# Attention over inducing points with two expert layers: the stacked weights of a chunk put in place by VectorE squares and DMA

**Profile.** How to read it: one execution, slowest core, us unless ns; L and a number is a source line. 1 busy time by engine, 2 the same in 40 slices (tenths; PEclk the granted TensorE clock), 3 DMA queues, 4 the chain that set the end, 5 groups by cost and what they waited for, 6 DMA issues and landing times.

```text
span 995.0 us, 13754 instructions
## 1 busy us (share of the span) xinstructions
PE 974.9 (98%) x4651; PEld 786.8 (79%) x4651; DVE 621.6 (62%) x1136; ACT 674.2 (68%) x1314; POOL 30.7 (3%) x42
## 2 busy tenths in 40 slices
PE   7798999999999999999999999999999999999998
PEld 4556888888888888888888888888888888888887
DVE  2278666666666666666666666666666675675654
ACT  3356777676676776766766766767767667667676
POOL 0092000000000000000000000000000000000000
PEclk9799999999999999999999999999999999999999
DMA  9900000000000000000000000000000000000000
GB/s 206 304 1 1 1 11 1 11 11 1 11 11 0 11 11 0 11 11 0 11 11 0 11 11 0 11 11 0 11 11 0 11 11 0 11 11 1 12 11 15
DMA packets 31924, 19.36 MB, mean 19 GB/s; under 512 B 26307, under 2 KB 30659, under 8 KB 30779
## 3 DMA queue, kind: packets, MB, share of 16 engines
q1 hardware_dynamic: 31899, 19.03, 7.5%
HBM read 12.63 MB, written 6.39 MB: 19 GB/s over the span
## 4 chain that ended last, share of the span: by engine, by line
PE 93%; DMA 3%; DVE 2%; SPq 1%; issue 0%; ACT 0%; DVEq 0%
PE ps L556 9%; PE ps L602 9%; PE ps L627 9%; PE ps L555 9%; PE ps L604 9%; PE ps L603 9%; PE ps L626 9%; PE ps L625 9%; PE ps L554 9%; PE ps L572 9%; DMA x_blk<-x_blocks 3%; PE ps L531 1%; DVE relu_lo L837 1%; PE ps L560 1%; SPq L313 1%; PE ps L432 0%
## 5 line engine op out<-in xcount | busy, mean ns | idle before, releaser
L868 DVE TENSOR_TENSOR gelu_lo<-gelu,gelu_hi 128x512 fp32r<-128x512 f32 (+1 forms) x400 | 271.3, 678 | 314.2 <-ACT gelu_hi L723 311.7
L722 ACT ACTIVATE gelu<-ps 128x512 f32<-128x512 f32 (+1 forms) x400 | 236.0, 590 | 262.1 <-PE ps L627 260.6
L837 DVE SCALAR_TENSOR_TENSOR relu_lo<-ps,relu_hi 128x512 fp32r<-128x512 f32 (+1 forms) x400 | 268.2, 671 | 10.1 <-ACT relu_hi L703 10.1
L703 ACT ACTIVATE relu_hi<-ps 128x512 fp32r<-128x512 f32 (+1 forms) x400 | 237.6, 594 | 9.6 <-PE ps L572 7.7
L723 ACT ACTIVATE gelu_hi<-ps 128x512 fp32r<-128x512 f32 (+1 forms) x400 | 232.8, 582 | 0.0
L554 PE MATMUL ps<-relu_lo,w_out_hi 128*128 128x512 f32 (+1 forms) x400 | 157.7, 394 | 2.7 <-DVE relu_lo L837 2.7
L556 PE MATMUL ps<-relu_hi,w_out_hi 128*128 128x512 f32 (+1 forms) x400 | 157.7, 394 | 0.0
L555 PE MATMUL ps<-relu_hi,w_out_lo 128*128 128x512 f32 (+1 forms) x400 | 155.8, 389 | 0.0
L572 PE MATMUL ps<-a_stack,g_stack 128*128 128x512 f32 (+1 forms) x400 | 155.6, 389 | 0.0
L602 PE MATMUL ps<-gelu_lo,w_out_hi 128*128 128x512 f32 (+1 forms) x399 | 154.7, 388 | 0.0
L627 PE MATMUL ps<-y_hi,w_in_hi 128*128 128x512 f32 (+1 forms) x400 | 154.6, 387 | 0.0
(11 more groups left out here) (95 smaller groups left out, 576.0 us busy)
## 6 DMA issues: line engine op xcount, KB each, us to landing
x_blk<-x_blocks SPq DMA_DIRECT2D x4, 960.0 KB, 15.9
w_out_sb<-w_out SPq DMA_DIRECT2D x2, 1024.0 KB, 28.9
w_in_sb<-w_in SPq DMA_DIRECT2D x2, 1024.0 KB, 30.2
x_blk<-x_blocks SPq DMA_DIRECT2D x8, 240.0 KB, 5.8
w_in_blk<-w_in_blocks SPq DMA_DIRECT2D x1, 1024.0 KB, 31.6
x_t<-x_transposed SPq DMA_DIRECT2D x1, 960.0 KB, 23.0
out_chunks<-out_sb SPq DMA_DIRECT2D x3, 240.0 KB, 2.7
out_chunks<-out_sb SPq DMA_DIRECT2D x3, 224.0 KB, 2.6
```

What stands on the lines that cost most here:

```text
L837: nc.vector.scalar_tensor_tensor(out=relu_lo[:, p % DEPTH, 0:n], in0=ps[:, h1_bank(i, p), 0:n], scalar=0.0, in1=relu_hi[:, p % DEPTH, 0:n] ...
L868: nc.vector.tensor_tensor(gelu_lo[:, f % DEPTH, 0:n], gelu[:, f % DEPTH, 0:n], gelu_hi[:, f % DEPTH, 0:n].bitcast(fp32), ALU.subtract).the ...
```

**Old kernel.**

- median of 3 runs: 995.94 us (995.73 to 996.66)
- the profiled execution's own time: 997.15 us
- its span: 995.0 us
- granted TensorE clock: 0.993 of full speed
- TensorE busy: 974.9 us (98%), 4651 matmuls
- TensorE weight loads: 786.8 us (79%)
- VectorE busy: 621.6 us (62%)
- ScalarE busy: 674.2 us (68%)
- DMA: 19.36 MB, 31924 packets
- chain that ended last: TensorE 93%, DMA 3%, VectorE 2%

**Task.**

```python
# x: (1, 12480, 128), inducing: (32, 128); all fp32
def mab(q, kv):
    s = (q @ kv.T) / sqrt(128)
    a = exp(s - s.max(-1))
    a /= a.sum(-1) + 1e-09
    return a @ kv
h = mab(inducing, x)                 # 32 x 128
x = mab(x, h)                        # 12480 x 128
g = x @ w_in;  x = maximum(0.01 * g, g) @ w_out          # 128 -> 2048 -> 128
g = x @ w_in2; x = (g / (1 + exp(-1.702 * g))) @ w_out2  # 128 -> 2048 -> 128
```

**Change tried.** The weights of chunk 0 are packed and transposed as before. Those of chunks 1 to 24 are rounded once (`a_hi`) and subtracted once (`a_lo`); VectorE's transpose turns each 32 x 32 square of both in place, and 16 DMAs within SBUF (four rows of squares, high and low part, two copies of each; 8 for the last chunk) put the squares in their places in `a_stack`. SyncE issues them between the stores. TensorE's four transposes a chunk and ScalarE's copy of their result are gone.

```diff
--- before.py
+++ after.py
@@ -113,6 +113,10 @@
         inv_mass = sb("inv_mass", [BLOCK, QUARTERS], fp32)
         a_norm = sb("a_norm", [BLOCK, 128], fp32)
         pack = sb("pack", [BLOCK, QUARTERS, 4, M], fp32)
+        a_hi = sb("a_hi", [BLOCK, 128], fp32)
+        a_lo = sb("a_lo", [BLOCK, 128], fp32)
+        a_hi_turned = sb("a_hi_turned", [BLOCK, 128], fp32)
+        a_lo_turned = sb("a_lo_turned", [BLOCK, 128], fp32)
 
 
         early = ExitStack()
@@ -190,6 +194,8 @@
         prep_steps = sem("prep_steps")
         pack_hi_ready = sem("pack_hi_ready")
         pack_ready, stack_turned, stack_ready = sem("pack_ready"), sem("stack_turned"), sem("stack_ready")
+        a_hi_ready, a_lo_ready, a_turned = sem("a_hi_ready"), sem("a_lo_ready"), sem("a_turned")
+        stack_loaded = [sem("stack_loaded0"), sem("stack_loaded1")]
         h1_ready, relu_ready, relu_split = sem("h1_ready"), sem("relu_ready"), sem("relu_split")
         h2_ready, gelu_ready, gelu_split = sem("h2_ready"), sem("gelu_ready"), sem("gelu_split")
         y_ready, y_copied, y_hi_ready, y_split = sem("y_ready"), sem("y_copied"), sem("y_hi_ready"), sem("y_split")
@@ -282,6 +288,22 @@
 
         def s2_group(p):
             return p // 2 + 3 if p % 2 == 1 and p // 2 + 3 < len(GROUPS2) else None
+
+        SQUARE = 32
+
+        def squares(chunk):
+
+            return [(first, min(SQUARE, block_rows(chunk) - first)) for first in range(0, block_rows(chunk), SQUARE)]
+
+        def square_rows(chunk):
+            return SQUARE * len(squares(chunk))
+
+        def stack_landed(chunk, half):
+
+            if is_last(chunk):
+                full = 16 * 4 * len(squares(0)) * ((chunk - 1 + half) // 2)
+                return full + 16 * 4 * len(squares(chunk))
+            return (chunk + half) * (16 * 4 * len(squares(0)) // 2)
 
         def step_prepare(i):
 
@@ -324,6 +346,21 @@
             sp.dma_start(w_out2_sb[:, :], w_out2).then_inc(w_out2_loaded, 16)
 
 
+            def load_stack(t):
+
+                sp.wait_ge(a_turned, t)
+                if t >= 2:
+                    sp.wait_ge(y_copied, t - 1)
+                for first, rows in squares(t):
+                    for turned, copies in ((a_hi_turned, (0, 1)), (a_lo_turned, (2, 3))):
+                        held = turned[first:first + SQUARE, :].rearrange("m (q r) -> m q r", q=QUARTERS)
+                        for c in copies:
+                            stack = a_stack[c * M:(c + 1) * M, t % 2, 0:chunk_tokens(t)].bitcast(fp32)
+                            sp.dma_start(stack.rearrange("m (q r) -> m q r", q=QUARTERS)[:, :, first:first + rows],
+                                         held[:, :, 0:rows]).then_inc(stack_loaded[t % 2], 16)
+
+            load_stack(1)
+            load_stack(2)
             for t in range(CHUNKS):
                 sp.wait_ge(out_copied, t + 1)
                 held = out_sb[:, t % 2, 0:chunk_tokens(t)].rearrange("c (q r) -> c q r", q=QUARTERS)
@@ -332,6 +369,8 @@
                     block_out = out_chunks[b, :, :].rearrange("c (q r) -> c q r", q=QUARTERS)
                     sp.dma_start(block_out[:, :, first - b * BLOCK1:end - b * BLOCK1],
                                  held[:, :, first - t * BLOCK:end - t * BLOCK]).then_inc(out_stored[t % 2], 16)
+                if t + 3 < CHUNKS:
+                    load_stack(t + 3)
             for half in range(2):
                 sp.wait_ge(out_stored[half], 16 * sum(len(stores(t)) for t in range(half, CHUNKS, 2)))
 
@@ -522,10 +561,6 @@
             def turn_pack(t, half):
 
                 pe.wait_ge(pack_ready, t + 1)
-                if not isinstance(t, int) or t >= 2:
-                    pe.wait_ge(y_copied, t - 1)
-                if at(t, 1):
-                    pe.wait_ge(shifted, 4)
                 rows = block_rows(t)
                 for q in range(QUARTERS):
                     last = nc.tensor.transpose(ps[:, Y_BANK[half], q * rows:(q + 1) * rows],
@@ -549,6 +584,8 @@
                         y = ps[:, Y_BANK[y_half], 0:n]
                         if at(t, 0) and f % 4 == 0:
                             pe.wait_ge(w1_ready, f // 4 + 1)
+                        if at(t, 1) and f == 0:
+                            pe.wait_ge(shifted, 4)
                         if f == 0 and (not isinstance(t, int) or t >= 2):
                             pe.wait_ge(y_copied, t - 1)
                         nc.tensor.matmul(y, w_tile(w_out1_hi, f), relu_lo[:, f % DEPTH, 0:n], start=(f == 0), stop=False)
@@ -560,8 +597,10 @@
                             nc.tensor.matmul(y, d_stack[:, :], a_stack[:, y_half, 0:n], start=False, stop=True).then_inc(y_ready, 1)
 
                     if exists(i):
-                        if p == 0:
-                            pe.wait_ge(stack_ready, i + 1)
+                        if p == 0 and at(i, 0):
+                            pe.wait_ge(stack_ready, 1)
+                        if p == 0 and not at(i, 0):
+                            pe.wait_ge(stack_loaded[half], stack_landed(i, half))
                         if at(i, 0) and p % 4 == 0:
                             pe.wait_ge(g_split, p // 4 + 1)
                         if at(i, 0) and p == 2:
@@ -626,9 +665,6 @@
                         nc.tensor.matmul(h2, w_tile(w_in2_lo, f), y_hi[:, y_half, 0:n], start=False, stop=False)
                         nc.tensor.matmul(h2, w_tile(w_in2_hi, f), y_hi[:, y_half, 0:n], start=False,
                                          stop=True).then_inc(h2_ready, 1)
-
-                    if p == STEP_STACK and exists(i + 1):
-                        turn_pack(i + 1, 1 - half)
 
             run_iterations(pe, iteration)
 
@@ -721,8 +757,6 @@
                         h2 = ps[:, h2_bank(t, f), 0:n]
                         nc.scalar.activation(gelu[:, f % DEPTH, 0:n], h2, ACT.Gelu_apprx_sigmoid)
                         nc.scalar.activation(gelu_hi[:, f % DEPTH, 0:n], h2, ACT.Gelu_apprx_sigmoid).then_inc(gelu_ready, 1)
-                    if p == STEP_STACK and exists(i + 1):
-                        stack_copy(i + 1, 1 - half)
 
             run_iterations(act, iteration)
 
@@ -806,15 +840,27 @@
                 nc.vector.tensor_tensor(a, e, inv_mass[0:rows, :].rearrange("p (q o) -> p q o", o=1).broadcast_to([rows, QUARTERS, M]),
                                         ALU.mult).then_inc(prep_steps, 1)
                 dve.wait_ge(prep_steps, done + 4)
-                if not isinstance(t, int) or t >= 1:
-                    dve.wait_ge(stack_turned, t)
+                if not at(t, 0):
+                    nc.vector.tensor_copy(a_hi[0:rows, :].bitcast(fp32r), a_norm[0:rows, :]).then_inc(a_hi_ready, 1)
+                    return
                 for s in (0, 1):
                     last = nc.vector.tensor_copy(pack[0:rows, :, s, :].bitcast(fp32r), a)
                 last.then_inc(pack_hi_ready, 1)
 
-            def prepare_lo(t):
-                dve.wait_ge(pack_hi_ready, t + 1)
+            def prepare_lo(t, half):
                 rows = block_rows(t)
+                if not at(t, 0):
+                    dve.wait_ge(a_hi_ready, t)
+                    nc.vector.tensor_tensor(a_lo[0:rows, :].bitcast(fp32r), a_norm[0:rows, :], a_hi[0:rows, :],
+                                            ALU.subtract).then_inc(a_lo_ready, 1)
+                    if not at(t, 1):
+                        dve.wait_ge(stack_loaded[1 - half], stack_landed(t - 1, 1 - half))
+                    wide = square_rows(t)
+                    nc.vector.transpose(a_hi_turned[0:wide, :], a_hi[0:wide, :])
+                    dve.wait_ge(a_lo_ready, t)
+                    nc.vector.transpose(a_lo_turned[0:wide, :], a_lo[0:wide, :]).then_inc(a_turned, 1)
+                    return
+                dve.wait_ge(pack_hi_ready, 1)
                 a = a_norm[0:rows, :].rearrange("p (q m) -> p q m", m=M)
                 for s in (2, 3):
                     last = nc.vector.tensor_tensor(pack[0:rows, :, s, :], a, pack[0:rows, :, s - 2, :], ALU.subtract)
@@ -824,7 +870,7 @@
             shift(0)
             g_piece(0)
             prepare(0)
-            prepare_lo(0)
+            prepare_lo(0, 0)
             for j in range(1, 4):
                 g_piece(j)
             shift(1)
@@ -870,7 +916,7 @@
                     if p == step_prepare(i) and exists(i + 1):
                         prepare(i + 1)
                     if p == step_prepare(i) + 1 and exists(i + 1):
-                        prepare_lo(i + 1)
+                        prepare_lo(i + 1, 1 - half)
 
             run_iterations(dve, iteration)
 
```

**After the run.** Run time stayed within half a per cent, down by 0.29%.

The kernel with the change takes 993.21 us (median of 20 runs, 990.07 to 995.65), before 995.91 us (20 runs, 994.66 to 998.24): a ratio of 0.9971, 95% interval 0.9963 to 0.9980. It is faster by 2.7 us, where 10.1 were forecast.

What follows compares the result with a forecast made beforehand. The prediction took TensorE to bound the kernel where the change acts: 995.9 less 10.6 for the transposes plus 0.5 for a late stack in the first iteration gives 985.8 us, range 984.6 to 995.0.

Steps and rivals of the forecast that it cites:

- The gain of the transposes: TensorE's stream, each of 24 chunks: four transposes removed, 0.44 us a chunk, 10.6 us in all, all on the path.
- Everything else is hidden behind TensorE: Where the change acts, matmuls follow without a gap, one each 0.23 us; ScalarE's and VectorE's work is off the path.
- VectorE's work in the loop: Last preparation of a chunk: a subtraction and two transposes at 0.3 us each, from 516.14 to about 517.1.
- The issue of a transfer: SyncE's 16 stack transfers at 0.45 us an issue: last starts at 523.9, stack hidden with 2.2 us to spare.
- The landing: After the last issue starts, the stack lands 2.4 us later, as the stores do, at 526.3.
- "Just in time" counted as free: Loop, at 0.61 us an issue: stack lands at 528.65, 0.2 us late, eating half of the gain.
- The first iteration: Iteration 0, where steps are shorter: 0.5 us allowed once for a late stack.
- The other side: Loop, 0.7 us an issue: stack 1.55 us late, each of 24 chunks loses 1.55, gains 0.44; 1022.6 us; slower 0.18.

**Why the forecast had the direction right and the size wrong.**

**The main cause of the outcome.** The four transposes of each chunk, which left TensorE's stream, were worth 0.47 us together, as 37.41 us a chunk before and 36.94 in the kernels without lateness show. But the stacked weights, now put in place by 16 DMAs that SyncE issues one behind the other, landed too late for TensorE, and the change lost most of what it had gained. With all the new work in place but nobody waiting for its transfers the kernel took 983.2 us, 13.0 below before. The change as made kept 2.7 of that: from the first chunk's end on it was 4.8 us longer than without the wait (877.50 against 872.69) and the stretch before the first chunk's end 4.5 us longer (29.76 against 25.25), together 9.3 of the 10.0 us between the two medians. The forecast had allowed 0.5 us for lateness in all. Two small mends, preparing one step earlier and leaving chunk 1 on TensorE, took the kernel to 985.6 us.

**The gain of the transposes: right, a little small.** I put it at 0.44 us a chunk, from 0.67 us for four transposes and a matmul where one matmul has 0.23. It measured 0.47.

**"Everything else is hidden behind TensorE": not in the first iteration.** The forecast gave VectorE's lighter preparation no worth, as VectorE has idle time. In the loop that holds. In the first iteration TensorE waits for VectorE behind the preparation of chunk 1, 1.75 and 0.40 us before the change and 1.20 once with it. Without the wait for the transfers this stretch was 1.86 us shorter than before (25.25 against 27.11), 1.4 more than its four transposes. This gain was not forecast, and the late stack of chunk 1 hid it.

**VectorE's work in the loop: right.** A subtraction and two transposes were put at 0.9 us; they took 0.70, from 515.87 to 516.57. A 128 x 128 transpose in squares took 0.26 to 0.30 us, with 0.23 from start to start, and VectorE's busy time did not move (621.6 and 619.7 us). The Trainium skill (VectorE: DVE Perf Modes, "The three transpose paths") says that this transpose turns blocks of 32 x 32 only, at 311 ns for 128 x 128 of two-byte elements; this trace has 0.26 to 0.30 us for four-byte ones.

**The issue of a transfer: the step that failed in the loop.** The forecast hid the 16 transfers with 2.2 us to spare. I took 0.45 us an issue, between 0.38 for a load of the same number of rows and 0.61 for a store with three-dimensional patterns on both sides. It measured 0.602 (median) with 0.645 from one to the next. Fifteen times the difference of 0.195, up to the start of the last one, is 2.9 us, more than the 2.2 us of slack that I counted. The stack transfers are shaped like the store (quarters and rows on both sides), and the row of the store was the one to take, read with care: its median of 0.61 lies between two groups, 0.53 us for the first store of nearly every chunk and 0.64 for the second, issued right behind it.

```profile
510.33 1.22 SPq L333 DMA_DIRECT2D out_chunks<-out_sb  x2
```

For 16 issues in a row the 0.64 is the nearer one, and it comes out as 0.645 from start to start. The landing, put at 2.4 us, was over-estimated: the row has 1.8, which hid part of the error. What was left is that the first matmul of nearly every chunk waited for the last transfer and started 1.33 to 1.45 us after the last issue's end: 37.08 us a chunk in place of 36.94, and 0.3 to 1.0 us more in the four chunks whose issues took longer.

**"Just in time" counted as free: wrong too.** I had worked out that 0.61 us an issue would land the stack 0.2 us late and cost half of the gain, and left it out of the sum, with no chance of its own. With no slack, an issue that once takes longer goes straight into the time: in one such window the 16 issues took 10.96 us in place of 10.35, and TensorE stood for 0.84. That the wider spread of the change (990.1 to 995.7 us) comes from this is not shown: with a step of slack four runs lay between 987.1 and 989.6, but the start of the first chunk alone differs by up to 4 us from one profile to another (60.7 to 64.7 us), in code that the change leaves alone.

**The first iteration: the other step that failed.** I allowed 0.5 us by feel, with no row. A step of iteration 0 has only four matmuls at its end and takes 0.94 us, against 2.3 in the loop, and the weights of chunk 1 are ready at 76.5 us; its 16 issues last until 87.9, and the matmul that needs them was due at 86.15. TensorE stood for 2.9 us, and then its granted clock was 0.50 for about 3 us, in which matmuls took 0.43 us in place of 0.23; that cost another 1.4 us. The two make up nearly all of the 4.5 us. Turning chunk 1 on TensorE again cut the stretch from 29.76 to 27.06 us, and the time from 993.2 to 989.5. The Trainium skill (TensorE: Matmul & The Clock Gate, "What's actually happening") describes a gate that sets the clock by how busy the array has recently been; the trace agrees, with 2.9 us of idle time ahead of the 0.50.

**The issuing engine, not the transfers.** With the low parts issued by GpSimd (0.55 us each) beside SyncE's high parts, the same bytes were issued in 5.2 us instead of 10.35, and a chunk took 36.94 us in place of 37.08. So it was not the many small packets. The Trainium skill (DMA: Bandwidth & Descriptors, "Issuing engines are not separate DMA queues") says that issuing from several engines saves only the sequencer's time, which is usually small beside the DMA. The first half agrees with this run. The second is not so here: each of these 16 KB transfers landed 1.8 us after its issue began, 0.60 of it the issue, and as the landings overlap and the issues do not, it is the 10.35 us of issuing that sets when the stack is there; the measurement decides.

**The other side, as I had put it** (0.7 us an issue, 1.55 us of waiting a chunk, 1022.6 us) did not come, but the risk was real, and larger than I had put it, since I had left out the clock: prepared one step later TensorE waited 2.2 us a chunk, ran at half clock behind nearly every wait, and the kernel took 1075.2 us.

**What to carry to other kernels.**

Many small transfers cost their issuing queue one issue each, and the issue did not depend on the size here (0.53 to 0.64 us for stores of 16 to 240 KB): multiply by the row of the transfer with the most similar shape, taken right behind another, and set the product against the window in the shortest iteration, not only in the steady one. When work leaves the critical engine for a chain that must be back in time, look for the step at which that chain starts: one step earlier was worth 5.8 us here, one later cost 82. A wait that ends exactly in time is not free: it has no room for the issue that takes longer once.

**What the runs showed of the hardware.**

- An issue by SyncE of a transfer of 128 pieces of 128 bytes within SBUF, quarters and rows on both sides, took 0.60 us, 0.645 from start to start, hardly varying (minimum 0.585) but for single ones of up to 1.6. By GpSimd the same took 0.55. A load of 128 whole rows of 128 bytes took 0.38.
- From the end of the last issue to the matmul that waited for the landing it was 1.33 to 1.45 us.
- The granted clock fell behind short idle times too: in the kernel prepared one step later, with 2.2 us of idle time in front of each chunk, its mean is 0.962, against 0.993, and it was 0.50 for a while behind 21 of 23 waits.
- The matmul in front of which a landing came just in time had 0.33 us to the next instead of 0.23, with hardly any idle time shown before it. The profile calls the gap in the weight loads "issue" (6.2 us, 18 times); these gaps are absent in the kernels in which TensorE does not wait for the transfers or the stack comes a step earlier, so the transfer was behind them.
